# Attention with halves of 288 queries: v's product in one piece, and the output turned back by 144 and 66 columns

### Which function is being tuned?

```python
scores = scale * np.matmul(q, k.transpose(0, 1, 3, 2))
thresh = np.max(scores, axis=-1, keepdims=True) - tau
scores = np.where(scores >= thresh, scores, -1000000000.0)
scores = scores - np.max(scores, axis=-1, keepdims=True)
attn = np.exp(scores)
attn = attn / (np.sum(attn, axis=-1, keepdims=True) + 1e-09)
return np.matmul(attn, v).astype(np.float32)
```

### What was edited?

The halves of the queries no longer overlap: each has 288. v's product is made as one piece in a step's fourth part. The copy to `oT` becomes two, 288 columns and the last 32 of them again to another place, so that 66 columns of `oT` hold the rest of the first half and 66 others, padded with zeros, that of the second. The turn back becomes two matmuls with 144 moving columns (both halves) and two with 66 columns of weights that add up in PSUM. Two small tables move to another part of SBUF. ScalarE's order is kept.

```diff
-    HQ = 2 * P + REM
+    HQ = S // 2
+    RH = REM // 2
+    OTW = HQ + REM + RH + 4
-    AT = (0, P, HQ, HQ + P, 2 * P)
+    AT = (0, P, HQ, HQ + P)
...
-    oT = [ar(f"oT{i}", [P, HQ], F32) for i in range(2)]
+    oT = [ar(f"oT{i}", [P, OTW], F32) for i in range(2)]
...
-                                               turned_p(n)[0:rows, kc, 2 * P * h:2 * P * h + HQ],
+                                               turned_p(n)[0:rows, kc, HQ * h:HQ * h + HQ],
...
-                pe.wait_ge(s_oe, n + 1)
+                pe.wait_ge(s_oe, 2 * (n + 1))
...
-                for c, (at, h) in enumerate(((0, 0), (P, 0), (REM, 1), (REM + P, 1), (0, 1))):
-                    ins = nc.tensor.matmul(o_ps[:, c * OW:(c + 1) * OW], oT[n % 2][:, at:at + P],
-                                           IE[:, n % H, h, :], start=True, stop=True)
+                both = o_ps[:, 0:FULL * OW].rearrange("p (h m w) -> p m h w", h=2, w=OW)
+                for m in range(2):
+                    nc.tensor.matmul(both[:, m, :, :], oT[n % 2][:, m * P:(m + 1) * P], IE[:, n % H, :, :],
+                                     start=True, stop=True)
+                last = o_ps[0:LASTQ, FULL * OW:CH * OW]
+                nc.tensor.matmul(last, oT[n % 2][:, HQ - RH:HQ - RH + LASTQ], IE[:, n % H, 0, :],
+                                 start=True, stop=False)
+                ins = nc.tensor.matmul(last, oT[n % 2][:, OTW - LASTQ:OTW], IE[:, n % H, 1, :], start=False, stop=True)
...
-                    if k == 0:
-                        values(i - 2, (4,))
...
                     if k == 3:
-                        values(i - 1, (0, 1))
-                    if k == 4:
-                        values(i - 1, (2, 3))
+                        values(i - 1, range(CH))
...
-                w, m, o = (P, FULL, P) if c < FULL else (REM, CH, LASTQ)
-                nc.scalar.activation(turned_p(n)[:, 0:m, AT[c]:AT[c] + w],
-                                     t_ps[:, 0:m * o].rearrange("p (k q) -> p k q", q=o)[:, :, 0:w],
-                                     ACT.Copy).then_inc(s_te, 1)
+                if c < FULL:
+                    dst = turned_p(n)[:, 0:FULL, AT[c]:AT[c] + P]
+                    src = t_ps[:, :].rearrange("p (k q) -> p k q", q=P)
+                else:
+                    dst = pT[n % 2][:, :].rearrange("p (k h q) -> p k h q", h=2, q=HQ)[:, :, :, 2 * P:HQ]
+                    src = t_ps[:, 0:CH * LASTQ].rearrange("p (k q) -> p k q", q=LASTQ)[:, :, 0:REM].rearrange(
+                        "p k (h q) -> p k h q", h=2)
+                nc.scalar.activation(dst, src, ACT.Copy).then_inc(s_te, 1)
...
-                nc.scalar.activation(oT[n % 2][:, :], o_ps[:, 0:HQ], ACT.Copy).then_inc(s_oe, 1)
+                nc.scalar.activation(oT[n % 2][:, 0:HQ], o_ps[:, 0:HQ], ACT.Copy).then_inc(s_oe, 1)
+                at = OTW - LASTQ + RH
+                nc.scalar.activation(oT[n % 2][:, at:at + RH], o_ps[:, HQ - RH:HQ], ACT.Copy).then_inc(s_oe, 1)
```

More of the change, by code:

```diff
@@ L130, in attention @@
     slot_at = ar("slot_at", [1, SLOTS], F32)
-    lower = ar("lower", [P, E + 1, E], F32)
     cnt = ar("cnt", [P, E], I32)
     nsl = ar("nsl", [P, E], F32)
-    pre = ar("pre", [P, E + 1, E], F32)
     se = ar("se", [P, E + 1], F32)
@@ L160, in attention @@
     prob = [[ar2(f"prob{i}{c}", [P, S], F32) for c in range(FULL)] + [p4[i]] for i in range(2)]
-    pT = [ar2(f"pT{i}", [P, CH * S + REM], F32) for i in range(2)]
+    pT = [ar2(f"pT{i}", [P, CH * S], F32) for i in range(2)]
+    pre = ar2("pre", [P, E + 1, E], F32)
+    lower = ar2("lower", [P, E + 1, E], F32)
     assert ar2.at <= nc.sbuf_usable_end, ar2.at
@@ L175, in turned_p @@
     def turned_p(n):
-        return pT[n % 2][:, 0:CH * S].rearrange("p (k q) -> p k q", q=S)
+        return pT[n % 2][:, :].rearrange("p (k q) -> p k q", q=S)
     def unit(q):
@@ L471, in turned_rest @@
                 at = FULL * S
-                dst = pT[n % 2][0:LASTK, at:at + 2 * HQ].rearrange("p (h q) -> p h q", q=HQ)[:, :, 0:2 * P]
+                dst = pT[n % 2][0:LASTK, at:at + S].rearrange("p (h q) -> p h q", q=HQ)[:, :, 0:2 * P]
                 nc.scalar.activation(dst, o_ps[0:LASTK, :].rearrange("p (h q) -> p h q", h=2),
@@ L556, in _ @@
                                     ALU.mult).then_inc(s_cst, 1)
+            nc.vector.memset(o_ps[D:P, FULL * OW:CH * OW], 0.0)
+            for t in oT:
+                nc.vector.memset(t[:, HQ:OTW], 0.0)
             for t in v1:
```

### What does the profiler show before the change?

One profiled execution on the slowest core, in us unless ns is written; L12 is line 12 of the kernel. 1 busy time (PEld: TensorE's weight loads), 2 busy tenths in 40 slices (PEclk: granted clock), 3 DMA queues, 4 the chain that ended last, 5 costly groups with the idle time before them and its releaser, 6 DMA issues. The chain is left out here.

```text
span 1139.7 us, 18335 instructions
## 1 busy us (share of the span) xinstructions
PE 1085.1 (95%) x5875; PEld 859.4 (75%) x5876; DVE 601.5 (53%) x1223; ACT 556.4 (49%) x997; POOL 522.2 (46%) x496
## 2 busy tenths in 40 slices
PE   4999999999996799999999997999999999999997
PEld 3777777777674688888888885788788788788886
DVE  5878877878882312121222222665646555565564
ACT  5777787787771312222222223545445445444453
POOL 7656787776622346447644762123132223222222
PEclk9999999999998899999999998899999999999999
DMA  4478232352213757776777683000101010010010
GB/s 120 140 225 227 74 105 73 91 182 70 60 34 111 264 185 259 274 262 234 287 266 284 231 258 126 4 19 19 38 10 29 1 46 18 9 37 19 1 38 19
DMA packets 59937, 135.34 MB, mean 119 GB/s; under 512 B 24280, under 2 KB 28120, under 8 KB 57056
## 3 DMA queue, kind: packets, MB, share of 16 engines
q0 software_dynamic: 14496, 84.94, 21.7%
q1 hardware_dynamic: 45376, 49.58, 14.3%
HBM read 76.83 MB, written 19.92 MB: 85 GB/s over the span
## 5 line engine op out<-in xcount | busy, mean ns | idle before, releaser
L1372 POOL TENSOR_TENSOR gl<-rc,gh 128x512 fp32r<-128x512 f32 (+1 forms) x80 | 92.9, 1181 | 300.9 <-ACT gh L1500 300.9
L992 POOL TENSOR_TENSOR ring<-raw,ring 128x1024 f32 (+1 forms) x64 | 151.0, 2389 | 46.3 <-DMA ring<-raw 46.2
L568 DVE TENSOR_REDUCE nmx<-sc_ps 128x1 f32<-128x576 f32 x160 | 120.5, 753 | 53.7 <-PE sc_ps L330 53.2
L450 ACT ACTIVATE ering<-sc_ps,nmx 128x576 f32<-128x576 f32 x160 | 117.8, 736 | 16.1 <-DVE nmx L568 14.3
L1403 PE MATMUL c_h<-c_xT,ring 128*128 128x512 f32 (+2 forms) x320 | 120.8, 378 | 3.1 <-DVE c_xT L1524 3.1
L1550 DVE TENSOR_SCALAR rc<-c_h 128x512 f32<-128x512 f32 (+1 forms) x80 | 51.0, 637 | 137.3 <-ACT ea L1487 135.5
L1404 PE MATMUL c_h<-c_xT,ring 128*128 128x512 f32 (+2 forms) x320 | 120.7, 377 | 0.0
L329 PE MATMUL sc_ps<-khl,qhh 128*128 128x288 f32 x320 | 106.6, 348 | 14.2 <-POOL khl L779 12.2
L1405 PE MATMUL c_h<-c_xT,ring 128*128 128x512 f32 (+2 forms) x320 | 119.7, 374 | 0.0
L1487 ACT ACTIVATE ea<-c_h 128x512 f32<-128x512 f32 (+1 forms) x80 | 44.4, 555 | 151.0 <-PE c_h L1405 151.0
L461 ACT ACTIVATE pT<-t_ps 128x512 f32<-128x512 f32 (+1 forms) x160 | 90.1, 563 | 55.4 <-PE t_ps L347 41.2
(11 more groups left out here) (199 smaller groups left out, 2295.9 us busy)
## 6 DMA issues: line engine op xcount, KB each, us to landing
ring<-raw POOLq DMA_DIRECT2D x16, 2048.0 KB, 10.7
raw<-in_moe_w_dram POOLq DMA_DIRECT2D x14, 2048.0 KB, 9.7
q_in<-in_q_dram SPq DMA_DIRECT2D x64, 144.0 KB, 2.8
k_in<-in_k_dram SPq DMA_DIRECT2D x64, 144.0 KB, 2.9
xs<-rows_in SPq DMA_DIRECT2D x25, 256.0 KB, 3.6
slots_out<-ys SPq DMA_DIRECT2D x25, 256.0 KB, 4.2
v<-in_v_dram SPq DMA_DIRECT2D x32, 128.0 KB, 2.1
first<-in_moe_w_dram SPq DMA_DIRECT2D x2, 2048.0 KB, 14.0
```

The source lines that it names most:

```text
L450: nc.scalar.activation(flat(ering[g % 2]), halves(sc_ps[g % NS]), ACT.Exp, bias=nmx[:, g % 4, 0:1]).then_inc(s_e, 1)
L568: nc.vector.reduce_max(nmx[:, at, 0:1], halves(sc_ps[g % NS]), AX_XY, negate=True).then_inc(s_max, 1)
L992: ins = nc.gpsimd.tensor_tensor(ring[:, bass.ds(side, 1), 2 * u + 1, w].rearrange("p o w -> p (o w)"), raw[u][:, w], ring[:, bass.ds(side, ...
```

### How long did it take before?

| | |
|---|---|
| median of 3 runs | 1140.1 us (1140.03 to 1141.66) |
| the profiled execution's own time | 1141.32 us |
| its span | 1139.7 us |
| mean granted TensorE clock | 0.982 |
| busy over the span | PE 95%, PEld 75%, DVE 53%, ACT 49%, POOL 46% |

### What was predicted before the run?

TensorE bounds the attention at 10.07 us a head; after the change a chain through ScalarE does: 2.6 + 1.28 + 2.9 + 0.6 + 0.75 + 2.4 = 10.5 us. With 15 us lost, 1155 us was predicted, 1134 to 1170; slower 0.75.

### What happened to the run time?

New time over old: 1.017, so slower.

The changed kernel takes 1160.5 us (median of 4 runs, 1159.6 to 1161.1), the kernel before 1140.9 us in the same comparison: ratio 1.017, 95% interval 1.0156 to 1.0184. It is slower by 19.6 us (1.7%). Its profiled execution took 1160.7 us, with a span of 1159.1 us and a mean granted clock of 0.983, as good as before.

What follows compares the result with a forecast made beforehand.

Steps and rivals of the forecast that it cites:

- TensorE bounds the attention before the change: In the attention, TensorE starts one head every 10.07 us, its pieces without a gap; ScalarE's slack needs equally evenly spread work.
- The saving on TensorE, 0.9 us a head: In the attention, v's product falls 0.55 us to 2.6 us and the turn back from 1.10 to 0.75 us.
- a chain through both engines: Per attention head, TensorE waits once for ScalarE: 10.5 us, or 11.1 us with the square, against 10.07.
- some of the 14 to 30 us may hide, so 15 us: Over 32 attention heads the longer chain costs 14 to 30 us; some may hide, so 15 us was taken.
- The strongest way to the other side: In the attention, ScalarE's chain overlaps the block, TensorE stays the bound, 0.9 us on 32 heads gives 1111 us; faster 0.18.

### Why was the prediction right?

The change put v's product, two fifths, two fifths and one fifth of it in three parts of a head's work, into one block of 2.57 us, and that is the main cause of the 19.6 us lost: with the three pieces put back, and everything else of the change kept, the kernel took 1128.7 us, and with one piece alone in the kernel before 1186.1 us, some 10 us of it from a lower clock. VectorE is not the cause: over the attention TensorE waited 2.8 us for it, out of 37, and ScalarE 6.8 us, less than the 12.3 us before the change.

- That TensorE bounds the attention before the change: right. It waited 3 us for other engines in 330 us then, and 37 us after the change. With the pieces put back a head took 9.69 us instead of 10.07, and the kernel 13 us less; so work saved on TensorE counts while ScalarE is fed evenly.
- The saving on TensorE, 0.9 us a head: right in size, 0.87 us measured. v's product takes 2.57 us for about 3.15 us, the turn back 0.81 us (210.03 to 210.84) for 1.10; 0.75 was estimated. Of the 0.87 us, 0.30 come from the merging itself: in three pieces the same product takes 2.87 us.
- That a head becomes as long as a chain through both engines (the block; scores and turn until ScalarE's copy; ScalarE's work up to the copy of the output; that copy; the turn back; TensorE's work from there to the next block): right, link by link. Forecast 2.6 + 1.28 + 2.9 + 0.6 + 0.75 + 2.4 = 10.5 us, measured 2.57 + 1.27 + 2.89 + 0.57 + 0.81 + 2.41 = 10.52 us (202.73, 205.30, 206.57, 209.46, 210.03, 210.84, 213.25); in heads where ScalarE also makes a square 11.1 forecast, 11.15 measured. TensorE does not wait at one place of the head, as was forecast, but at the turns (22.7 us in all) and at the turn back (11.5 us). The chain's links are shown by moving them: with the copies of the output made in ScalarE's idle time the kernel took 1147.4 us, with the copy of k moved there 1151.9 us, block and shapes unchanged.
- That some of the 14 to 30 us may hide, so 15 us: the size that was off, by 5 us. The allowance had no row behind it, and hardly anything hid: the attention ends 19.5 us later, and all of it is in the end time. The forecast's own sum, 10.5 us in the 16 rounds without a square and 11.1 us in the 15 with one against 10.07, gives 22 us. (The upper end is also a slip: 32 heads with a square would make 33 us, not 30.)
- The strongest way to the other side, ScalarE's chain overlapping the block, 1111 us: it did not. ScalarE's order holds the copy of the output behind two chunks' copies, two exponentials and the copy of k; and with the copies of the output made right behind the block the kernel still took 1147.4 us, as the turns went on waiting for ScalarE (22.6 us). The part of it that is true is that TensorE saves work: with three pieces 0.57 us a head are saved, and the kernel is 13 us faster than before the change.

The Trainium skill says on its page "PSUM — Partial Sum Buffer", section "Engine vs sequencer instructions": "ScalarE/VectorE/GpSimdE queues are strict FIFO." This trace agrees: the output was ready at about 205.4 and ScalarE idle until 206.57, and its copy still began at 209.46, in its place in the order.

A slip in what was expected of one piece alone in the kernel before: the second copy of the output was priced at 0.3 us of the chain. Two copies, of 288 and 32 columns, cost 0.06 us more than one of 320 (0.57 against 0.51 us from the first copy's start to the turn back), though the second is 0.23 us long: it began 0.14 us before the first one ended (209.75 against 209.89). On the page "ScalarE: Activation LUTs", section "What ACT_TABLE_LOAD costs", the Trainium skill says that back-to-back ACTIVATEs overlap by about 93 ns. In this trace it is a little more, from 0.10 us (207.07 against 207.17) to 0.15 us (209.83 against 209.98).

### What carries over to other kernels?

Where engines work in program order and feed each other, pieces of the bounding engine's work that lie between another engine's tasks are not only overhead to be merged: they are the time in which the other engine does its share. Here the merging saved 0.30 us of TensorE's time a head, and the kernel with it took 31.8 us longer than the same kernel with the pieces apart (1160.5 against 1128.7 us). Before gathering such pieces, add up the other engine's tasks from the end of the block to the point where the first engine needs a result back; if this chain and the block are longer than a round of the first engine, the saving turns into a wait. And a block needs its consumer placed right behind it in the consumer's own order, not where it stood when the pieces ended later.

### What did the runs show of the hardware that was not expected?

- With one piece alone TensorE's granted clock was 0.91 in two stretches of 40 us in which it was busy for 34.9 and 35.7 us, while in the changed kernel, busy for 34.4 and 35.0 us in the same stretches, it was 1.00. The clock fell to its lower level for part of four heads. The busy time of a stretch doesn't tell the two kernels apart, nor do TensorE's waits just before: 0.74 and 0.30 us, or 1.14 and 0.30 us, before the clock fell in two of these heads, and 0.74 and 0.36 us, and 1.14 and 0.36 us, in the changed kernel, whose clock stayed. What does is not shown here.
- A short ScalarE copy behind another costs the engine much less than its own length: after the copy of 32 columns (0.23 us long, from 209.75) the next operation began at 209.83.
